# Four of six token tiles of the second MLP in pairs, with the 2x2 block product of W_in by seven block products

**Trace summary.** How to read it: one execution, slowest core, us unless ns; L and a number is a source line. 1 busy time by engine, 2 the same in 40 slices (tenths; PEclk the granted TensorE clock), 3 DMA queues, 4 the chain that set the end, 5 groups by cost and what they waited for, 6 DMA issues and landing times.

```text
span 886.0 us, 12911 instructions
## 1 busy us (share of the span) xinstructions
PE 880.2 (99%) x5146; PEld 728.9 (82%) x5146; DVE 299.4 (34%) x461; ACT 291.2 (33%) x540; POOL 156.7 (18%) x126
## 2 busy tenths in 40 slices
PE   8999999999999999999999999999999999999998
PEld 8998888888888888878888888888888888888886
DVE  7756244434433542433354322222221221221111
ACT  4543222232223223222454422322322322322322
POOL 5879314322421511220000000000000000000000
PEclk9999999999999999999999999999999999999999
DMA  9454222312421322222430000000000000000000
GB/s 265 154 190 128 67 57 70 87 39 65 115 72 32 94 65 62 63 69 59 150 90 18 0 1 1 37 1 1 36 1 1 36 1 0 36 1 1 36 0 36
DMA packets 37836, 49.54 MB, mean 56 GB/s; under 512 B 5873, under 2 KB 30322, under 8 KB 37778
## 3 DMA queue, kind: packets, MB, share of 16 engines
q1 hardware_dynamic: 37248, 48.52, 18.7%
q10 hardware_dynamic: 530, 0.20, 0.1%
HBM read 36.11 MB, written 4.72 MB: 46 GB/s over the span
## 4 chain that ended last, share of the span: by engine, by line
PE 99%; issue 0%; DVE 0%; ACT 0%; POOL 0%; POOLq 0%
PE h L1013 45%; PE acc L1042 44%; PE a_bank L892 3%; PE pair L925 2%; PE pair L938 1%; PE a_bank L950 1%; PE pair L911 0%; PE pair L918 0%; PE acc L875 0%; PE pair L875 0%; PE h L892 0%; PE acc L960 0%; PE acc L971 0%; PE h L971 0%; PE pair L892 0%
## 5 line engine op out<-in xcount | busy, mean ns | idle before, releaser
L1013 PE MATMUL h<-xs,win_hi 128*128 128x512 f32 (+1 forms) x1212 | 340.2, 383 | 0.6 <-DVE g_lo L796 0.6
L796 DVE TENSOR_TENSOR g_lo<-h,g_hi 128x512 fp32r<-128x512 f32 (+1 forms) x202 | 134.3, 665 | 524.3 <-ACT g_hi L591 524.3
L1013 PEld LDWEIGHTS h<-xs,win_hi 128*128 128x128 f32 x1212 | 219.9, 188 | 45.6 <-issue 1.6
L591 ACT ACTIVATE g_hi<-h 128x512 fp32r<-128x512 f32 (+1 forms) x202 | 116.6, 577 | 258.3 <-PE acc L1042 257.1
L587 ACT ACTIVATE h<-h 128x512 f32<-128x512 f32 (+1 forms) x202 | 113.4, 562 | 263.6 <-PE h L1013 260.7
L1042 PE MATMUL acc<-g_hi,wout_hi 128*128 128x512 f32 (+1 forms) x606 | 167.7, 379 | 0.0
L1042 PE MATMUL acc<-g_hi,wout_lo 128*128 128x512 f32 (+1 forms) x606 | 167.6, 379 | 0.0
L1042 PE MATMUL acc<-g_lo,wout_hi 128*128 128x512 f32 (+1 forms) x606 | 167.6, 378 | 0.0
L1013 PE MATMUL h<-xs,win_lo 128*128 128x512 f32 (+1 forms) x606 | 164.2, 379 | 0.0
L1013 PEld LDWEIGHTS h<-xs,win_lo 128*128 128x128 f32 x606 | 111.1, 188 | 21.9
L1042 PEld LDWEIGHTS acc<-g_hi,wout_hi 128*128 128x128 f32 x606 | 111.2, 188 | 21.6
(11 more groups left out here) (92 smaller groups left out, 370.7 us busy)
## 6 DMA issues: line engine op xcount, KB each, us to landing
arena<-in_rk SPq DMA_DIRECT2D x46, 192.0 KB, 3.4
mid<-in_wts SPq DMA_DIRECT2D x16, 384.0 KB, 7.3
arena<-in_wts SPq DMA_DIRECT2D x16, 384.0 KB, 3.6
xs<-xt SPq DMA_DIRECT2D x117, 48.0 KB, 2.0
arena<-in_k SPq DMA_DIRECT2D x22, 192.0 KB, 3.6
arena<-in_r SPq DMA_DIRECT2D x22, 192.0 KB, 4.1
arena<-in_v SPq DMA_DIRECT2D x22, 192.0 KB, 3.8
out<-mid SPq DMA_DIRECT2D x5, 768.0 KB, 3.2
```

The source lines that it names most:

```text
L591: act.activation(g_hi[:, g % 2, 0:c1 - c0], h_cols(g), ACT.Copy).then_inc(g_done, 1)
L796: dve.tensor_tensor(g_lo[:, g % 2, cols], h_cols(g), f32(g_hi[:, g % 2, cols]), ALU.subtract).then_inc(glo_done, 1)
L1013: ins = pe.matmul(hb, w[:, f, kd, :], x_part(lo, par, kd)[:, c0:c1], start=i + kd == 0, stop=i == 2 and kd == KD - 1)
```

**Timings so far.**

- time, median of 3 runs: 887.54 us (887.16 to 889.62)
- profiled execution's own time: 887.84 us
- its span: 886.0 us
- PE (matmul) busy: 880.2 us, 99%
- PEld (weight load): 728.9 us, 82%
- DVE: 299.4 us, 34%
- ACT: 291.2 us, 33%
- POOL: 156.7 us, 18%
- chain that ended last: PE 99%

**Computes.**

```python
x = attention(r, k, v, w, u)              # (3072, 384)
h = x @ w_in                              # 384 -> 2048
g = h * sigmoid(1.702 * h)
x = g @ w_out                             # 2048 -> 384
h = x @ w_in2
g = h * tanh(log1p(exp(h)))               # Mish
out = g @ w_out2
```

**Modification.** Tiles 0 and 1 of layer 2 stay as they are. Tiles 2 and 3, and tiles 4 and 5, become two pairs. In a pair two feature blocks are taken together (8 groups of a pair, `quad`), and the product of the 2x2 blocks of W_in (two feature blocks, inner blocks 0 and 1) with the 2x2 blocks of x (inner blocks 0 and 1, two tiles) is made by seven block products in place of eight. The third inner block is multiplied as before. Each of the seven still has the three matmuls of high and low parts.

GpSimd makes four sums of weight blocks for each group (`weight_sums`, while tile 1 runs), four sums of x blocks for each pair (`x_sums`), and the low parts of both. ScalarE makes their high parts. The result of a unit is now the sum of what stands in two banks: the bank of running sums, which goes on adding through the group, and a part that ScalarE copies out to SBUF (`copy_x`); VectorE adds them into the buffer `h_sum` in SBUF (`pair_sum`), where gate and split read it. There is one `h_sum`. The outputs of a pair's second tile are added up in three banks of their own.

```diff
@@ -44,8 +44,15 @@
 HALF = 10
 LATE = 8
 UNITS = [[(f, 0, TT // 2) for f in range(HALF)] + [(f, TT // 2, TT) for f in range(HALF)] + [(f, 0, TT) for f in range(HALF, NF)]]
-UNITS += [[(f, 0, TT) for f in range(NF)] for _ in range(2 * NT - 1)]
-BASE = [sum(len(u) for u in UNITS[:t]) for t in range(2 * NT + 1)]
+PLAIN = 2
+TILES = NT + PLAIN
+PAIRS = (NT - PLAIN) // 2
+FP = NF // 2
+QUADS = PAIRS * FP
+UNITS += [[(f, 0, TT) for f in range(NF)] for _ in range(TILES - 1)]
+BASE = [sum(len(u) for u in UNITS[:t]) for t in range(TILES + 1)]
+B21, B11, X20, T2, T3, T4, B22, T1, X21 = range(9)
+FACTORS = 9
...
+        SUMS = 3
+        at = [0]
+        def free(cols, of):
+            at[0] += cols
+            assert at[0] <= ARENA
+            return of[:, at[0] - cols:at[0]]
+        s_hi = free(FP * SUMS * P, arena_late).rearrange("p (j k n) -> p j k n", j=FP, k=SUMS)
+        s_lo = free(FP * SUMS * P, arena_late).rearrange("p (j k n) -> p j k n", j=FP, k=SUMS)
+        x_more = free(2 * TT, arena_late).rearrange("p (l t) -> p l t", l=2)
+        shared = free(3 * TT, arena)
+        s4_more = free(2 * P, arena_late).rearrange("p (l n) -> p l n", l=2)
+        w_raw = [shared[:, i * TT:(i + 1) * TT].rearrange("p (f k n) -> p f k n", f=2, k=2) for i in range(2)]
+        w_sums = shared[:, 2 * TT:3 * TT].rearrange("p (k n) -> p k n", k=SUMS + 1)
+        h_sum, x_copy = shared[:, 0:TT], shared[:, TT:2 * TT]
+        seventh = shared[:, 2 * TT:3 * TT]
...
+        def factor(i, lo):
+            if i in (B21, B11):
+                return xt_late[:, i, lo]
+            if i == X20:
+                return x_more[:, lo]
+            if i in (T2, T3, T4):
+                return xs[:, lo, i - T2, :]
+            return xs[:, lo, KD + i - B22, :]
+        def raw_of(p, i):
+            t0 = PLAIN + 2 * p
+            if i in (T2, T3, T4):
+                return mid_cols(0, i - T2)
+            tile, kd = {B11: (t0, 0), B21: (t0, 1), X20: (t0, 2), T1: (t0 + 1, 0), B22: (t0 + 1, 1), X21: (t0 + 1, 2)}[i]
+            return mid_cols(tile, kd)
+        def fourth(j, lo):
+            return s4_more[:, lo] if j == FP - 1 else (win_hi, win_lo)[lo][:, 2 * j + 1, 0, :]
+        def pair_unit(n):
+            q, c = divmod(n, 4)
+            p, j = divmod(q, FP)
+            return p, j, c // 2, 2 * j + c % 2
...
+        def pair_bank(i, kd):
+            return ((a_bank[:, :], y_bank, b_bank), acc)[i][kd]
+        x_bank, sum_bank = h_bank[BASE[TILES] % 2], h_bank[(BASE[TILES] + 1) % 2]
         def run_tiles(tile, layer):
-            for t in range(layer * NT, layer * NT + NT):
-                tile(layer, t % 2, t, t == layer * NT + NT - 1)
+            last = TILES - 1 if layer else NT - 1
+            for t in range(layer * NT, last + 1):
+                tile(layer, t % 2, t, t == last)
...
+            def load_raw(j):
+                if j >= 2:
+                    sp.wait_ge(w_sum, 4 * (j - 1))
+                else:
+                    sp.wait_ge(wout_ready, 2 * NF - 2)
+                    sp.wait_ge(win_ready, 2 * NF)
+                for i in range(2):
+                    sp.dma_start(w_raw[j % 2][:, i], wts_d[1, 2 * j + i, :, 0, 0:2 * P].rearrange("p (k n) -> p k n", k=2)).then_inc(w_raw_in[j % 2], 16)
+            for j in range(2):
+                load_raw(j)
...
@@ -537,6 +642,68 @@
             for n in range(2 * B, NT * B):
                 prepare(n)
                 rest(n)
+            def factor_lo(p, i):
+                pool.wait_ge(f_hi, p * FACTORS + i + 1)
+                pool.tensor_tensor(factor(i, 1), raw_of(p, i), f32(factor(i, 0)), ALU.subtract).then_inc(f_lo, 1)
+            def weight_sums(j):
+                pool.wait_ge(w_raw_in[j % 2], 32 * (j // 2 + 1))
+                if j:
+                    pool.wait_ge(w_lo, 2 * j)
+                raw = w_raw[j % 2]
+                pool.tensor_tensor(w_sums[:, 0], raw[:, 1, 0], raw[:, 1, 1], ALU.add).then_inc(w_sum, 1)
+                pool.tensor_tensor(w_sums[:, 2], raw[:, 0, 0], raw[:, 1, 0], ALU.subtract).then_inc(w_sum, 1)
+                pool.wait_ge(w_sum, 4 * j + 1)
+                pool.tensor_tensor(w_sums[:, 1], w_sums[:, 0], raw[:, 0, 0], ALU.subtract).then_inc(w_sum, 1)
+                pool.wait_ge(w_sum, 4 * j + 3)
+                pool.tensor_tensor(w_sums[:, 3], raw[:, 0, 1], w_sums[:, 1], ALU.subtract).then_inc(w_sum, 1)
+            def weight_lo(j):
+                pool.wait_ge(w_sum, 4 * (j + 1))
+                pool.wait_ge(w_hi, 2 * j + 1)
+                pool.tensor_tensor(s_lo[:, j], w_sums[:, 0:SUMS], f32(s_hi[:, j]), ALU.subtract).then_inc(w_lo, 1)
+                pool.wait_ge(w_hi, 2 * j + 2)
+                pool.tensor_tensor(fourth(j, 1), w_sums[:, SUMS], f32(fourth(j, 0)), ALU.subtract).then_inc(w_lo, 1)
+            def x_sums(p):
+                t0 = PLAIN + 2 * p
+                if p == 0:
+                    for kd in range(2):
+                        pool.wait_ge(out_done[kd], NT)
+                    pool.wait_ge(stored_first, 16)
+                b12 = mid_cols(t0 + 1, 0)
+                pool.tensor_tensor(raw_of(p, T3), raw_of(p, B22), b12, ALU.subtract).then_inc(t_sum, 1)
+                pool.wait_ge(t_sum, 4 * p + 1)
+                pool.tensor_tensor(raw_of(p, T1), b12, raw_of(p, B11), ALU.subtract).then_inc(t_sum, 1)
+                pool.wait_ge(t_sum, 4 * p + 2)
+                pool.tensor_tensor(raw_of(p, T2), raw_of(p, B22), raw_of(p, T1), ALU.subtract).then_inc(t_sum, 1)
+                pool.wait_ge(t_sum, 4 * p + 3)
+                pool.tensor_tensor(raw_of(p, T4), raw_of(p, B21), raw_of(p, T2), ALU.subtract).then_inc(t_sum, 1)
+            for i in (B21, B11, X20):
+                factor_lo(0, i)
+            weight_sums(0)
+            for j in range(FP):
+                weight_lo(j)
+                if j + 1 < FP:
+                    weight_sums(j + 1)
+                if j == 0:
+                    x_sums(0)
+                if j == 1:
+                    for i in (T2, T3, T4):
+                        factor_lo(0, i)
+            for i in (B22, T1, X21):
+                factor_lo(0, i)
+            for p in range(1, PAIRS):
+                pool.wait_ge(f_lo, p * FACTORS)
+                x_sums(p)
+                for i in range(FACTORS):
+                    factor_lo(p, i)
         @block.scalar
...
@@ -673,10 +840,115 @@
                             split_out(1, s - 1)
                     if s == 1 and t == NT:
                         split_out(1, NF - 1)
-                copy_out(layer, t)
+                    if t == NT and s in (4, 7, 10):
+                        factor_hi(0, (B21, B11, X20)[s // 3 - 1])
+                    if t == NT + 1:
+                        if s == 4:
+                            for i in (T2, T3, T4):
+                                factor_hi(0, i)
+                        if s % 2 and s < NF - 1:
+                            weight_hi(s // 2)
+                        if s == NF - 2:
+                            weight_hi(FP - 1)
+                if t < TILES - 1:
+                    copy_out(layer, t)
+            def weight_hi(j):
+                act.wait_ge(w_sum, 4 * (j + 1))
+                act.activation(s_hi[:, j], w_sums[:, 0:SUMS], ACT.Copy).then_inc(w_hi, 1)
+                if j < FP - 1:
+                    act.wait_ge(h_done, BASE[TILES - 1] + 2 * j + 2)
+                act.activation(fourth(j, 0), w_sums[:, SUMS], ACT.Copy).then_inc(w_hi, 1)
+            def factor_hi(p, i):
+                if p:
+                    done, count = {B21: (sum_ready, 1), B11: (sum_ready, 1), X20: (x_ready, 3), T2: (sum_ready, 2), T3: (sum_ready, 2),
+                                   T4: (x_ready, 3), B22: (x_ready, 4), T1: (sum_ready, 3), X21: (sum_ready, 4)}[i]
+                    act.wait_ge(done, 4 * (FP * p - 1) + count)
+                    act.wait_ge(t_sum, 4 * p + 4)
+                elif i in (B21, B11, X20):
+                    for b in range(B):
+                        act.wait_ge(moved[b], 16 * MOVES * (NT - 1))
+                    act.wait_ge(out_done[1], NT)
+                elif i in (T2, T3, T4):
+                    act.wait_ge(h_done, BASE[NT + 1])
+                    act.wait_ge(t_sum, 4)
+                else:
+                    act.wait_ge(h_done, BASE[NT + 2])
+                    act.wait_ge(t_sum, 4)
+                act.activation(factor(i, 0), raw_of(p, i), ACT.Copy).then_inc(f_hi, 1)
+            def pair_gate(n):
+                g = BASE[TILES] + n
+                act.wait_ge(sum_done, n + 1)
+                act.activation(h_sum, h_sum, GATES[1]).then_inc(g_full, 1)
+                act.wait_ge(g_used, g - 1)
+                act.wait_ge(g_full, g + 1)
+                act.activation(g_hi[:, g % 2], h_sum, ACT.Copy).then_inc(g_done, 1)
+            def copy_x(m):
+                q, c = divmod(m, 4)
+                act.wait_ge(x_ready, m + 1)
+                if c == 1:
```

(237 more changed lines are left out.)

**Estimate beforehand.** TensorE was taken to bound the changed stage, layer 2. From 887.5 us, 10.9 us of matmuls go and 3.4 us of stalls come back, giving 880.0 us; half a microsecond for handovers makes 880.5 us, range 878.3 to 884.5.

**Effect.** The edit hardly moved the run time (-0.46%).

| | before | after |
|---|---|---|
| time, median | 887.44 us (5 runs) | 883.70 us (5 runs) |
| ratio | | 0.9954, 95% interval 0.9939 to 0.9968 |
| span of the profiled execution | 886.0 us | 882.0 us |
| matmuls recorded | 5146 | 5098 |
| start of the last matmul | 882.4 us | 877.1 us |

The kernel is 0.46% faster, 3.7 us by the medians and 4.1 us by the spans. The 48 matmuls that went are worth 48 x 0.2267 = 10.9 us, so by the spans 6.8 us came back. The two profiled executions started alike: VectorE's first subtraction `g_lo` begins at 21.0 and 20.9 us.

What follows compares the result with a forecast made beforehand.

Steps and rivals of the forecast that it cites:

- Main cause of the gain: TensorE in layer 2: 33 matmuls of W_in replace 36 in each of 16 groups; 48 at 0.227 us save 10.9 us.
- the last sum of a group: VectorE's tightest place in a group inside a pair: some 0.4 us to spare, so TensorE should not stall there.
- 2.6 us and handovers without a size: Wait for the next sum on VectorE: gate, rounding, subtraction and sum, about 2.6 us plus handovers, against 3.9 us of matmuls.
- The strongest rival: Sum chain doesn't fit the uneven spacing; TensorE stands 1 us in each of 16 groups, 896 us; slower by over 0.3%: 0.04.
- First group: Start of the first group: TensorE waits for GpSimd's third subtraction, each about 1.3 us, after ScalarE's rounding; 1.5 us lost.
- Between the pairs: Change from one pair to the next: nine roundings on ScalarE push copies and gates back; 1.4 us lost.
- End: End of the kernel: nothing is left to cover the last gate; 0.5 us lost.
- half a microsecond for handovers: Added to the summed time of 880.0 us for handovers that come late, with no single place named.

**Why the prediction was right on the direction and took the losses too small.**

The time, 883.7 us, lies in the range of 878.3 to 884.5 us, and the kernel is faster as forecast. The forecast gain was 7 us and the measured one 3.7 us by the medians (887.44 to 883.70 us) and 4.1 us by the spans (886.0 to 882.0 us). The gain was right in its source and its losses were mis-sized. What was missed is GpSimd's work stretching VectorE's subtractions, 1.65 us, and a 768 KB store that goes out too late, 1.2 us.

**Main cause of the gain.** TensorE is never idle in layer 2 of the kernel before, and the seven block products take away 3 of 72 matmuls in each of 16 groups. A matmul costs 0.2267 us, so 10.9 us go. This term held. In the steady groups the sums of VectorE hide as computed: a group takes 15.64 us = 69 x 0.2267 us. They have less room than forecast: the prediction gave the last sum of a group some 0.4 us to spare, and it had 0.24 us, as the chain from the start of a sum to the end of its subtraction takes 2.81 us, where the forecast had 2.6 us and handovers without a size. The strongest rival, a wait of 1 us in every group, did not come about.

**First group, forecast 1.5 us, measured 2.2 us.** The prediction counted GpSimd's three subtractions (low parts) at 1.3 us each and had TensorE wait 1.5 us for the third. This wait is there, but measured 0.89 us. A wait of 0.34 us for ScalarE's copy of a bank was not in it, and neither was the largest one, of 0.93 us. VectorE's subtraction was taken at 0.69 us, a duration read where one operand lies in PSUM; the new one has both operands in SBUF, and with GpSimd's sums of x blocks beside it, it took 1.75 us, 1.06 us more. VectorE's next sum of two banks waits for it, as there is one buffer for these sums, and TensorE waits for that sum. With GpSimd's sums moved to a stretch in which VectorE doesn't subtract, all subtractions of the first group took 0.69 us and the gaps fell from 2.17 to 1.23 us.

The Trainium skill, "SBUF — State Buffer", section "Who interferes with whom", says that a VectorE instruction with two SBUF inputs contends with a GpSimd instruction that reads SBUF, and one with at most one SBUF input, outside the 2-port performance modes, does not. These traces agree: the sum, with one input in a bank, took 691 to 694 ns in all 64 executions, five of them beside GpSimd, and the subtraction took 691 to 1755 ns. The kernel before shows it too: a subtraction with both operands in SBUF took 0.55 us with GpSimd idle and 0.75 and 1.40 us beside it, while the one that reads a bank never took over 0.69 us.

**Between the pairs, forecast 1.4 us, measured 2.3 us** (2.5 us with the small distances behind). The forecast had ScalarE's nine roundings pushing copies and gates back, and this part is there. What it lacked is the same stretched subtraction, 1.40 us in place of 0.69 us. With GpSimd's work for the second pair cut to one column of 512, so that nothing stretched it, 2.27 us became 1.56 us. With ScalarE's nine roundings spread over two groups, which also took GpSimd's work away from the subtraction, it became 0.50 us. So 0.71 us are the stretch and 1.06 us the order of ScalarE's work; what makes up the last 0.50 us was not tried apart.

**End, forecast 0.5 us, measured 0.85 us of TensorE's gaps and 1.2 us of store.** No term of the prediction spoke of the store. In the kernel before each tile is stored while the next is computed, and only the last tile's three 256 KB pieces stand at the end. In a pair both tiles end together, and the first tile's copies stood behind the last gates, so that its 768 KB went out 0.6 us ahead of the last pieces. The end took 4.87 us in place of 3.66 us from the last matmul. With the copies of the first tile placed between the last gates it took 3.72 us. The 0.85 us themselves are 0.47 us for the last gate and rounding, 0.16 us for the last subtraction and two restarts of 0.11 us; the prediction had too little for them.

**The sum.** 10.9 us of matmuls less 5.6 us of gaps less 1.2 us of store gives 4.1 us. Of the 6.8 us lost, the forecast had 3.9 us, with half a microsecond for handovers in it. GpSimd beside VectorE (0.94 and 0.71 us) and the store (1.2 us) make 2.9 us, which is what was missing. That the other 3.9 us came out so closely is partly luck: the wait for the third subtraction was put 0.6 us too high and the handovers 0.2 us (0.3 us of small distances), and the copy of a bank (0.34 us), the end (0.35 us) and ScalarE's order between the pairs (0.16 us) were left out or put too low by as much. The cause of the small gain was then shown from the other side: with the early store, the x sums moved, the roundings spread and three low parts made by VectorE, the gaps were 1.7 us and the kernel took 878.41 us against 886.85 us, a ratio of 0.9902 (0.9885 to 0.9918).

What stays open is the 0.34 us at the start of the first group, where TensorE waits for ScalarE's copy, and the 0.86 us at the end; no run tries to take them away.

**What to carry to other kernels.**

A change that takes a few per cent of the matmuls away leaves its steady part easy to sum; the losses lie where it begins, changes over and ends, and there every queue has to be laid out instruction by instruction, in ScalarE's order of copies and roundings above all. A duration read from a row holds for that row's operands: when an operand moves from PSUM to SBUF, look at what GpSimd does beside it. When tiles are taken in pairs, look at what the first tile of the last pair still has to store.

**What the runs showed of the hardware that was not expected.**

- The stretch of a VectorE instruction by GpSimd shows as its duration, not as idle time before it: 1755, 1396, 1046 and 789 ns in place of 692, and the list of waits then names VectorE's next instruction, not GpSimd. GpSimd's own sum that began meanwhile was stretched too, from 1.29 to 1.62 us.
- The subtraction's end follows from GpSimd's end and not from its own start, as if it were held until the other has ended. In all four stretched subtractions, and in the eight of the edited kernels' traces, GpSimd's instruction had started first, and the subtraction ended 0.55 us after that instruction's end, whether it had begun 0.08 or 1.06 us behind it. Twice the subtraction started 0.57 us ahead of GpSimd's instruction, and neither was stretched.
- After a wait the first two matmuls start 0.31 to 0.34 us apart in place of 0.227 us, so each wait costs 0.08 to 0.11 us more than its length.
- ScalarE's gate and rounding took 0.63 us each from and to SBUF, against 0.58 and 0.60 us from the bank.
- Two executions of kernels that are alike in layer 1 differ by up to 2.4 us in when the first unit's subtraction starts (20.3 to 22.7 us), and keep the difference from there on, while each gap in layer 2 that an edit leaves alone repeats within 0.05 us. For edits worth a microsecond the distances of the starts are the sharper measure.
